# A fused attention, mixture-of-experts and dense kernel: the expert router moved into the attention stage

## The chip, the cores and the metric

The kernel runs on one core of one Trainium2 chip. The metric is device time in microseconds (us), from the start of the program on the core to its end; lower is better. Five engines run their own instruction streams and meet only at semaphores: PE (TensorE, matrix products; PEld is its weight loads), DVE (VectorE), ACT (ScalarE), POOL (GpSimd) and SP (SyncE, which here only issues DMAs). A DMA issued by SP goes through queue q1, one issued by POOL through queue q0; both are carried by the same 16 DMA engines.

## What is computed

Three layers, all in fp32. Attention over 4 batches of 8 heads (576 tokens, head width 64) with a mask that keeps scores within `tau` of the row's maximum; a router that gives each of the 2304 tokens to one of 8 experts; the expert's two products; and a dense layer pair with a softplus.

```python
scores = scale * np.matmul(q, k.transpose(0, 1, 3, 2))
thresh = np.max(scores, axis=-1, keepdims=True) - tau
attn = softmax(np.where(scores >= thresh, scores, -1e9)); x = attn @ v   # x: [2304, 512]
xn = x / (np.linalg.norm(x, axis=-1, keepdims=True) + 1e-06)
en = expert_emb / (np.linalg.norm(expert_emb, axis=-1, keepdims=True) + 1e-06)
logits = xn @ en.T / tau2
expert_idx = np.argmax(logits, axis=1)          # gate_w: softmax(logits) at expert_idx
for e in range(8):
    out[mask] = gate_w[mask, None] * (np.maximum(x[mask] @ w1[e], 0.0) @ w2[e])
y = softplus(out @ w_in) @ w_out
```

## The kernel before

Three functions, each a block of five instruction streams with a barrier between blocks: `attention`, `experts`, `last_layer`.

**Attention** is a software pipeline over 32 heads (n = 8 * batch + head). Step i works on several heads at once: POOL and ACT split q and k of head i+2 into a rounded high part and a low part (`hi`, `q_lo`, `k_lo`); PE computes the scores of heads i and i+1 (into `sc_ps`, whose row maxima DVE takes) and the transposed scores of head i-1 (`scores_T`, L236 and L237 in `st_ps`); ACT takes the exponential (L338), DVE masks it (L442, `pT`), PE multiplies by the values (`values`, L275, `out_ps`) for heads i-1 and i-2. Each step has five sub-steps k = 0..4. At k = 2 ACT writes the negated maxima (`neg_max`), POOL adds their low part (`max_lo`, L513), and at k = 3 PE transposes them (`max_T`, L286). At k = 4 PE transposes the 66 rows of the finished head i-2 (`out_T`, L303, five transposes) and ACT copies them out (`o_copy`). One step later DVE takes a reciprocal and POOL writes the normalized head to `X` and `XR` (`write_x`, L523 and L526). The second half of a head's values (k = 3 of step n+1 on) needs v of head n, which SP loads (`load_v`, L181 and L184) once the products of head n-2 are done, into one of two buffers. The first six and the last steps are written out, steps 5 to 24 are a hardware loop. SP also writes zeros over the 25 * 128 slot rows in DRAM (`slots_in`, five DMAs of 1.25 MB in steps 0 to 4, 2 KB per descriptor row), and in step 25 loads the first expert's weights into `raw[0]` and `raw[1]` (L221, L223, 2 MB each).

**Experts** starts with the router. All 18 token tiles of `X` (128 x 512) are transposed by PE (L796) and copied by ACT or DVE into `xg`; ACT or DVE sums their squares (L926, L1005); every four tiles PE multiplies by the normalized embeddings (L807) and transposes the logits back. Then DVE alone normalizes, takes the argmax, builds a one-hot `oh`; PE ranks the tokens (L839, L840); DVE forms prefix sums, the row `dest` of every token, and tables of which expert a slot belongs to. POOL splits the first expert's weights meanwhile (DMA cast L724, subtraction L710) and, once `dest` is there, scatters the 18 tiles by indirect DMA (L747). SP then loads the slots one by one (`xs`, L672 and L676), and the 25 slots are worked off: `x_T` (PE L848), `x_hi` and `x_lo` (ACT, DVE), `up` (PE L861 to L863), relu, `h_T`, `down_`. Seven warm-up products (L73) stand ahead of slot 0. While PE works on expert e, POOL prepares the weights of expert e+1 in the other half of `ring`.

**last_layer** gathers the rows by `dest`, scales them by `gate`, and does the two dense products.

The two places at which the order is decided by hand and that matter below: every engine's stream is in program order, so a wait in it holds all that is behind it; and each of the queues q0 and q1 is fed in the order in which its engine issues.

Of the kernel before, what the change touches and what calls it, by code (L numbers as in the profile page):

```python
# [4 lines left out]
F32 = mybir.dt.float32  # L5
# [7 lines left out]
P = 128  # L13
# [17 lines left out]
LOOP_FROM, LOOP_TO = 5, 25  # L31
HALF = S // 2
TILES = 2 * CH
QUARTER = KD * F1

# [38 lines left out]


def attention(nc, sem, pb, start, ident, X, XR, raw, qT, kT, v, tau, w1, w2, xs_dram):

    ar = Arena(nc, start)
# [3 lines left out]
    qhh = [ar(f"qhh{i}", [P, SP_], F32R) for i in range(4)]  # L82
    qlm = [ar(f"qlm{i}", [P, SP_], F32R) for i in range(4)]
    khl = [ar(f"khl{i}", [P, SP_], F32R) for i in range(4)]
    kh1 = [ar(f"kh1{i}", [P, SP_], F32R) for i in range(4)]
    VW = D + 2
    v1 = [ar(f"v1{i}", [P, CH, VW], F32) for i in range(2)]
    ering = [ar(f"ering{i}", [P, S], F32) for i in range(2)]
    pT = [[ar(f"pT{i}{c}", [P, S], F32) for c in range(CH)] for i in range(2)]
    oT = [ar(f"oT{i}", [VW, SP_], F32) for i in range(2)]  # L90
    os_ = [ar(f"os{i}", [P, CH, VW], F32) for i in range(2)]
    rden = [ar(f"rden{i}", [P, CH], F32) for i in range(2)]
    mx = [ar(f"mx{i}", [P, CH], F32) for i in range(2)]
    mt = ar("mt", [P, CH * P + REM], F32R)
    identr = ar("identr", [P, P], F32R)
    zeros = ar("zeros", [P, DM], F32)
# [5 lines left out]
    assert ar.at <= nc.sbuf_usable_end, ar.at  # L102
# [4 lines left out]
    tr_ps = pb("tr_ps", [P, BANK], F32)  # L107

# [9 lines left out]

    s_tau = sem("s_tau")
    s_qin = [sem(f"s_qin{i}") for i in range(2)]  # L120
# [5 lines left out]
    s_zero = sem("s_zero")  # L126
# [20 lines left out]
    s_x = sem("s_x")  # L147
# [4 lines left out]
    LEAD = 3  # L152

    def stages(eng, body):
        for i in range(-1, LOOP_FROM):
            body(i, i)
        with eng.Fori(LOOP_FROM, LOOP_TO - 3, 4) as t:
            for u in range(4):
                body(t + u, LOOP_FROM + u, loop=True)
        for i in range(LOOP_TO, HEADS + 3):  # L160
            body(i, i)

    def live(i, off, loop):
        return loop or 0 <= i + off < HEADS

    def score_pair(i, r, k):

        return (i, r, 0, k + LEAD) if k < CH - LEAD else (i + 1, r + 1, 1, k - (CH - LEAD))

    def value_half(i, r, j):  # L170

        n, j = (1, j - 6) if j >= 6 else (2, j + 4)
        return i - n, r - n, -n, j // CH, j % CH

    def load_twice(eng, dst, src, h, sem_):
        for t in range(2):
            eng.dma_start(dst[t * D:(t + 1) * D, :],
                          src[bass.ds(h, 1), :, :].rearrange("o d s -> (o d) s")).then_inc(sem_, 16)
# [1325 lines left out]
```

## Time and profile before

| | us |
|---|---|
| median of three runs | 1237.08 |
| lowest, highest | 1234.64, 1238.83 |
| the profiled execution: its time | 1243.07 |
| the profiled execution: its span | 1241.5 |
| attention (to the last write of `XR`) | 0 to 404.3 |
| router, scatter, first slot's preparation | 404.3 to 489.0 |
| 25 expert slots | 489.0 to 806 |
| last layer | 806 to 1241.5 |

All times below are microseconds from the start of the span unless they are marked ns. The span is cut by what the engines do: rows of a stretch give the busy time of each engine in it, and rows of the timeline give single instructions with the idle time ahead of them and what ended it.

### The profile page before, as it was taken

The page shows a single profiled execution, that of the slowest core. Times are in us where ns is not written, and L with a number is a line of the kernel's source. Part 1 is how long each engine was busy: PE and PEld are TensorE (multiplying, and loading weights), DVE is VectorE, ACT ScalarE, POOL GpSimd, SP SyncE. Part 2 cuts the span into 40 slices and gives each one's busy share as a digit, 9 for nine tenths or more (in the row PEclk, how much of TensorE's full clock was granted, in tenths as well). Part 3 has the DMA queues.
Part 4 walks back from the last instruction along what each step waited for, and adds up shares of the span by engine and source line. Part 5 has one row for each costly group of instructions (what it writes and reads, how often), then busy time and mean ns, then how long its engine had stood idle before and what let it go on. Part 6 is the DMA issues. An engine that isn't in the chain of part 4 may idle for free. (4 is left out here: it accounts for less than half of the span.)

```text
span 1241.5 us, 18364 instructions
## 1 busy us (share of the span) xinstructions
PE 1140.3 (92%) x5793; PEld 916.9 (74%) x5794; DVE 604.8 (49%) x995; ACT 544.9 (44%) x987; POOL 456.4 (37%) x429
## 2 busy tenths in 40 slices
PE   3999999999998723999999999979999999999997
PEld 3777877877876312788888888758878878878886
DVE  3666666666664650222222222165665565565564
ACT  2666666666664400212222222164544554544454
POOL 3333333333320534645566645523313313322222
PEclk9999999999999965999999999989999999999999
DMA  3462122222520636658767878410000000000000
GB/s 109 132 192 73 52 67 71 53 66 71 174 44 10 180 145 225 230 173 304 264 246 232 309 246 303 162 43 18 18 35 18 18 34 17 17 34 18 1 34 18
DMA packets 59278, 138.25 MB, mean 111 GB/s; under 512 B 24024, under 2 KB 24024, under 8 KB 56416
## 3 DMA queue, kind: packets, MB, share of 16 engines
q0 software_dynamic: 14464, 84.94, 20.1%
q1 hardware_dynamic: 44768, 52.73, 13.9%
q8 instruction: 25, 0.41, 0.1%
q14 instruction: 21, 0.17, 0.0%
HBM read 76.83 MB, written 22.54 MB: 80 GB/s over the span
## 5 line engine op out<-in xcount | busy, mean ns | idle before, releaser
L1237 POOL TENSOR_TENSOR gl<-rc,gh 128x512 fp32r<-128x512 f32 (+1 forms) x80 | 92.9, 1183 | 297.4 <-ACT gh L1365 297.4
L275 PE MATMUL out_ps<-pT,v 128*66 128x288 f32 x640 | 187.8, 408 | 10.9 <-DVE pT L442 10.3
L710 POOL TENSOR_TENSOR ring<-raw,ring 128x1024 f32 (+1 forms) x72 | 171.9, 2415 | 58.5 <-DMA ring<-raw 58.4
L431 DVE TENSOR_REDUCE mx<-sc_ps 128x1 f32<-128x576 f32 x160 | 121.1, 757 | 135.8 <-PE sc_ps L237 133.0
L338 ACT ACTIVATE ering<-st_ps,esc 128x576 f32<-128x576 f32 x160 | 118.6, 741 | 46.0 <-PE st_ps L237 34.8
L442 DVE SCALAR_TENSOR_TENSOR pT<-st_ps,thr,ering 128x576 f32<-128x576 f32 x160 | 128.5, 803 | 7.8 <-ACT ering L338 7.8
L1268 PE MATMUL c_h<-c_xT,ring 128*128 128x512 f32 (+2 forms) x320 | 119.7, 374 | 3.1 <-DVE c_xT L1389 3.1
L1270 PE MATMUL c_h<-c_xT,ring 128*128 128x512 f32 (+2 forms) x320 | 119.5, 373 | 0.0
L1269 PE MATMUL c_h<-c_xT,ring 128*128 128x512 f32 (+2 forms) x320 | 119.3, 373 | 0.0
L236 PE MATMUL st_ps<-qhh,khl 128*128 128x288 f32 x320 | 119.1, 388 | 0.0
L1283 PE MATMUL c_o<-ring,gh 128*128 128x512 f32 x288 | 115.2, 400 | 1.4 <-POOL gl L1237 1.4
L275 PEld LDWEIGHTS out_ps<-pT,v 128*66 128x66 f32 x640 | 84.0, 137 | 44.0 <-DVE pT L442 15.1
L1415 DVE TENSOR_SCALAR rc<-c_h 128x512 f32<-128x512 f32 (+1 forms) x80 | 51.0, 637 | 133.9 <-ACT ea L1352 132.1
L236 PE MATMUL sc_ps<-khl,qhh 128*128 128x288 f32 x320 | 96.4, 316 | 20.3 <-DVE identr L472 14.3
L1284 PE MATMUL c_o<-ring,gh 128*128 128x512 f32 x288 | 113.9, 395 | 0.0
L1285 PE MATMUL c_o<-ring,gl 128*128 128x512 f32 x288 | 113.8, 395 | 0.0
L1352 ACT ACTIVATE ea<-c_h 128x512 f32<-128x512 f32 (+1 forms) x80 | 44.4, 555 | 147.3 <-PE c_h L1270 147.3
L523 POOL TENSOR_TENSOR X<-os,rden 128x256 f32 (+1 forms) x32 | 19.6, 614 | 220.3 <-DVE rden L453 220.3
L1098 DVE TENSOR_TENSOR htl<-b_ht,hth 128x512 fp32r<-128x512 f32 x50 | 32.2, 686 | 131.3 <-ACT hth L960 131.3
L237 PE MATMUL sc_ps<-khl,qlm 128*128 128x288 f32 x320 | 91.9, 301 | 0.0
L237 PE MATMUL st_ps<-qlm,kh 128*128 128x288 f32 x320 | 89.5, 294 | 0.0
L861 PE MATMUL b_h<-ring,xth 128*128 x200 | 81.8, 409 | 2.2 <-DVE xtl L1087 1.7
(178 smaller groups left out, 2342.4 us busy)
## 6 DMA issues: line engine op xcount, KB each, us to landing
ring<-raw POOLq DMA_DIRECT2D x18, 2048.0 KB, 10.2
raw<-in_moe_w_dram POOLq DMA_DIRECT2D x14, 2048.0 KB, 9.0
q_in<-in_q_dram SPq DMA_DIRECT2D x64, 144.0 KB, 2.8
k_in<-in_k_dram SPq DMA_DIRECT2D x64, 144.0 KB, 2.8
slots_in<-zeros SPq DMA_DIRECT2D x5, 1280.0 KB, 5.9
xs<-slots_in SPq DMA_DIRECT2D x25, 256.0 KB, 5.0
slots_out<-ys SPq DMA_DIRECT2D x25, 256.0 KB, 4.3
v<-in_v_dram SPq DMA_DIRECT2D x32, 128.0 KB, 2.2
```

The lines of the kernel that those rows point to most:

```text
L236: nc.tensor.matmul(out[:, h, :], stat1[:, w], mov1[:, m], start=True, stop=False)
L237: ins = nc.tensor.matmul(out[:, h, :], stat2[:, w], mov2[:, m], start=False, stop=True)
L275: nc.tensor.matmul(out_ps[0:VW, 0:HALF], v1[rn % 2][:, c, :], pT[rn % 2][c][:, h * HALF:(h + 1) * HALF], start=c == 0, stop=c == CH - 1).t ...
L338: nc.scalar.activation(flat(ering[b]), halves(st_ps[b]), ACT.Exp, scale=esc[:, :]).then_inc(s_e, 1)
L431: nc.vector.reduce_max(mx[rn % 2][:, c:c + 1], halves(sc_ps), AX_XY).then_inc(s_max, 1)
L442: nc.vector.scalar_tensor_tensor(out=flat(pT[rn % 2][c]), in0=halves(st_ps[b]), scalar=thr[:, :], in1=flat(ering[b]), op0=ALU.is_ge, op1=A ...
L710: ins = nc.gpsimd.tensor_tensor(ring[:, bass.ds(side, 1), 2 * u + 1, w].rearrange("p o w -> p (o w)"), raw[u][:, w], ring[:, bass.ds(side, ...
L1268: nc.tensor.matmul(h_ps[fc % 2][:, 0:n], w_hi, x_hi, start=kc == 0, stop=False)
L1269: nc.tensor.matmul(h_ps[fc % 2][:, 0:n], w_hi, x_lo, start=False, stop=False)
L1270: ins = nc.tensor.matmul(h_ps[fc % 2][:, 0:n], w_lo, x_hi, start=False, stop=kc == KD - 1)
L1283: nc.tensor.matmul(o_ps[t][:, :], g_hi, w_hi, start=fc == 0, stop=False)
L1284: nc.tensor.matmul(o_ps[t][:, :], g_hi, w_lo, start=False, stop=False)
```

## The change

The router no longer has a phase of its own.

- **Logits.** `out_T` is no longer five transposes with `ident` but five fp32 products of oT (stationary) with `IE`, a 66 x 74 matrix per head: the identity in the first 66 columns, the head's 64 rows of the normalized, temperature-scaled expert embeddings in the last 8. So each head's partial logits come out beside its output. POOL scales them (`LP`), one more small operation in `write_x`.
- **Ranking per batch.** Three times inside the attention, and once behind it, DVE sums the partial logits of a batch over its heads and takes the argmax (`choose_a`, `choose_b`), PE ranks the batch's tokens (`rank`, six products of fp32r), DVE turns ranks into row numbers (`places`), ACT sums squares (`sum_squares`, one of five chunks per step) and POOL scatters five chunks, in three successive steps. The expert of a token is known then but not how many tokens an expert gets, so each expert has its own region of 2496 rows in DRAM (`rows_in`), and slots are read from computed rows.
- **Zeros.** A slot's rows beyond the last token must be finite. SP writes 7 * 128 rows of zeros in step 2, and in step 29, when three batches are placed, for every expert the next 768 rows: eight DMAs of 1.5 MB, written as 1536 descriptor rows of 1 KB each. The last batch's scatter waits for them.
- **First expert's weights.** They are loaded in step 4 (was 25) into `first[0..1]`, cast by two DMAs that POOL issues in step 5, and split by POOL in eight pieces in steps 7 to 12, 16 and 17.
- **Tables and gates.** The slot tables are made at the end of the attention's DVE stream (`tables`); gates and final slot rows (`gates`) stand at the head of the experts' DVE stream, five chunks of squares, Sqrt and Exp at the head of ACT's. 24 warm-up products stand ahead of slot 0.
- All attention steps are written out; the loop is gone.

```diff
@@ attention, SP @@
+            sp.dma_start(emb_sb[:, :], emb).then_inc(s_emb, 16)
...
+                if i == 4:
+                    sp.dma_start(first[0][:, :].rearrange("p (kc f) -> p kc f", f=F1),
+                                 w1[0].rearrange("(kc p) f -> p kc f", p=P)).then_inc(s_e0, 16)
+                    sp.dma_start(first[1][:, :].rearrange("p (kc d) -> p kc d", d=DM),
+                                 w2[0].rearrange("(kc p) d -> p kc d", p=P)).then_inc(s_e0, 16)
...
+                if i == batch_end(B - 2) + 3:
+
+                    sp.wait_ge(s_tail, 1)
+                    for e in range(E):
+                        at = sp.value_load(tail_row[0:1, e:e + 1], min_val=0, max_val=E * CAP - TAIL * P)
+                        sp.dma_start(xs_dram[bass.ds(at, TAIL * P), :].rearrange("(p s) (h d) -> p (s h) d", p=P, h=2),
+                                     zeros[:, :].unsqueeze(1).to_broadcast([P, 2 * TAIL, DM // 2])).then_inc(s_zero, 16)
@@ attention, PE @@
+                    ins = nc.tensor.matmul(tr_ps[:, c * OW:(c + 1) * OW], oT[n % 2][:, c * P:(c + 1) * P],
+                                           IE[:, n % H, :], start=True, stop=True)
...
+                    if k == 1 and batch_at(i, 2) is not None:
+                        rank(batch_at(i, 2))
@@ attention, ACT @@
+            act.wait_ge(s_emb, 16)
+            nc.scalar.activation(square[0:E, :], emb_sb[:, :], ACT.Square, accum_out=es[:, 0:1]).then_inc(s_es, 1)
+            act.wait_ge(s_es, 1)
+            nc.scalar.activation(es[:, 1:2], es[:, 0:1], ACT.Sqrt).then_inc(s_es, 1)
+            act.preload_act_table_set("exp_and_others")
@@ attention, DVE @@
+                    if k == 1 and batch_at(i, 1) is not None:
+                        choose_a(batch_at(i, 1))
+                    if k == 3 and batch_at(i, 1) is not None:
+                        choose_b(batch_at(i, 1))
+                    if k == 1 and batch_at(i, 2) is not None:
+                        places(batch_at(i, 2))
@@ attention, POOL @@
+                if i == 5:
+                    pool.wait_ge(s_e0, 32)
+                    for u in range(2):
+                        pool.dma_start(unit(2 * u), first[u][:, :]).then_inc(rt.s_cast[u], 16)
...
+            def scatter(b, chunks):
+                if b == B - 1:
+                    pool.wait_ge(s_zero, 16 * (E + 1))
@@ experts, POOL @@
+            pool.wait_ge(rt.s_scat, 16 * B * CH)
+            pool.wait_ge(rt.s_sq, B * CH)
+            load_raw(1, raw2, w2_v[1])
@@ experts, PE @@
-            warm_up(nc, h_ps[0], ring[:, 0, 0, :], 7)
+            warm_up(nc, wu_ps, ring[:, 0, 0, :], 24)
```

POOL's stream, from the last of step 5 to step 6, before. `mt` is the maxima that PE's `max_T` needs, `qlm` and `khl` are the splits of q and k; the number behind a name is its buffer.

```order
L513 TENSOR_TENSOR mt<-mx_97,mt 128x5 [waits s_mhi]
L505 TENSOR_TENSOR khl_71<-k_in_59,khl_71 64x576 [waits s_mt,s_qlo,s_khi]
L520 REGISTER_ALU [waits s_klo]
L523 ISA [waits s_rd]
L523 ISA
L523 TENSOR_TENSOR X<-os_93,rden_95 128x4x64
```

The same place of the change:

```order
L774 TENSOR_TENSOR mt<-mx_117,mt 128x5 [waits s_mhi]
L766 TENSOR_TENSOR khl_134<-k_in_75,khl_134 64x576 [waits s_mt,s_qlo,s_khi]
L817 DMA ring<-first_69 128x4096 [waits s_e0,s_klo]
L817 DMA ring<-first_70 128x4096
L789 TENSOR_TENSOR LP_88<-os_83,rden_115 128x5x8 [waits s_rd]
L791 TENSOR_TENSOR XF<-os_83,rden_115 128x4x64
L794 TENSOR_TENSOR XR<-os_83,rden_115 64x64
L752 TENSOR_TENSOR qlm_127<-q_in_72,qhh_123 128x576 [waits s_qhh]
L774 TENSOR_TENSOR mt<-mx_116,mt 128x5 [waits s_mhi]
```

Between step 5's `khl` and step 6's work POOL now waits for `s_e0`, the landing of 4 MB of weights, and issues two DMAs.

SP's stream at the end of the attention, before: the last three loads of v (heads 29, 30 and 31) stand in a row.

```order
L181 DMA v_77<-in_v_dram 128x4x64 [waits s_pv]
L184 DMA v_77<-in_v_dram 64x64
L181 DMA v_76<-in_v_dram 128x4x64 [waits s_pv]
L184 DMA v_76<-in_v_dram 64x64
L181 DMA v_77<-in_v_dram 128x4x64 [waits s_pv]
L184 DMA v_77<-in_v_dram 64x64
```

The change, the last of the eight zero DMAs and what follows, with the numbers of the rows (the first of the eight is row 197):

```order
189 L262 DMA v_78<-in_v_dram 64x64
190 L260 DMA v_79<-in_v_dram 128x4x64 [waits s_pv]
191 L262 DMA v_79<-in_v_dram 64x64
192 L260 DMA v_78<-in_v_dram 128x4x64 [waits s_pv]
193 L262 DMA v_78<-in_v_dram 64x64
194 L307 TENSOR_LOAD tail_row [waits s_tail]
195 L307 ISA x2
196 L308 ISA
197 L308 DMA rows_in<-zeros 1536x1x256
...
225 L308 DMA rows_in<-zeros 1536x1x256
226 L260 DMA v_79<-in_v_dram 128x4x64 [waits s_pv]
227 L262 DMA v_79<-in_v_dram 64x64
```

The load of v for the last head (row 226) now stands behind 12.6 MB of zeros in the same queue.

## Rows read from the trace of the kernel before

**Rows 1.** Busy time by stretch: us, each engine (instructions), granted clock, DMA share, GB/s.

```profile
60.00:400.00 340.00, 330.03 (x2031) 268.66 (x2030) 215.02 (x317) 217.11 (x401) 105.29 (x141) 1.00 0.28 80
404.30:489.00 84.70, 36.25 (x150) 18.17 (x150) 38.56 (x86) 17.70 (x40) 41.78 (x37) 0.69 0.52 171
489.00:800.00 311.00, 308.74 (x1472) 252.26 (x1472) 65.80 (x99) 68.30 (x123) 173.96 (x94) 1.00 0.73 254
```

**Rows 2.** Timeline of PE, router: start, duration, engine, line, what, [idle before <-releaser].

```profile
483.12 3.33 PE L73 MATMUL b_h<-ring 128*128 128x512 f32 x7 [30.42 <-DMA slots_in<-X,dest]
486.24 1.06 PE L848 MATMUL b_tr<-ident,xs 128*128 128x128 f32 x4
488.95 0.79 PE L861 MATMUL b_h<-ring,xth 128*128 x1 [1.66 <-DVE xtl L1087]
```

**Rows 3.** Timeline of DVE, router.

```profile
430.27 10.21 DVE L1005 CUSTOM_DVE_ANT_0 junk<-X 128x512 f32<-128x512 f32 x1
...
452.75 0.30 DVE L1046 COPY pf<-b_ht 128x144 f32<-128x144 f32 x1 [1.22 <-issue]
...
455.27 0.16 DVE L1060 TENSOR_SCALAR ti<-pf 128x8 int32<-128x8 f32 x1
455.47 0.17 DVE L1061 TENSOR_SCALAR ti<-ti 128x8 int32<-128x8 int32 x1
```

**Rows 4.** Timeline of POOL: the last head's write, one of 18 scatters.

```profile
404.05 0.28 POOL L526 TENSOR_TENSOR XR<-os,rden 64x64 f32<-64x64 f32 x1
...
460.01 0.98 POOL L747 DMA_INDIRECT slots_in<-X,dest  x1 [0.30 <-issue]
```

**Rows 5.** Timeline of ACT, router: a sum of squares and a table load.

```profile
411.02 0.61 ACT L926 ACTIVATE junk<-X 128x512 f32<-128x512 f32 x1
411.54 0.19 ACT L926 ACTIVATION_READ_ACCUMULATOR junk<-X 128x1 f32 x1
...
448.88 1.28 ACT L946 ACT_TABLE_LOAD   x1
```

**Rows 6.** Timeline of POOL, end of step 5 and step 6 of attention.

```profile
82.73 1.43 POOL L505 TENSOR_TENSOR khl<-k_in,khl 64x576 fp32r<-64x576 f32 x1 [0.17 <-POOL mt L513]
91.19 0.61 POOL L523 TENSOR_TENSOR X<-os,rden 128x256 f32 x1 [7.04 <-DVE rden L453]
```

**Rows 7.** Timeline of PE, step 6: the transposes of the maxima.

```profile
96.17 0.77 PE L286 MATMUL tr_ps<-identr,mt 128*128 128x128 f32 x4
```

**Rows 8.** SP's DMA lines: the five zero writes; landing of L223, issued at 328.4.

```profile
L218 SPq DMA_DIRECT2D slots_in<-zeros x5: 587/588/589, 29.5 to 83.9; - x5
...
DMA to landing us min/median/max: 13.2/13.2/13.2
```

**Rows 9.** Loads of q and k (L177) issued behind those weights, 326 to 345: landing.

```profile
DMA to landing us min/median/max: 5.9/8.1/12.1
```

**Rows 10.** Timeline of SP: the load of v for head 30.

```profile
373.20 0.37 SPq L181 DMA_DIRECT2D v<-in_v_dram  x1
```

**Rows 11.** Timeline of PE: head 31's first products with v, and its last five.

```profile
394.47 1.16 PE L275 MATMUL out_ps<-pT,v 128*66 128x288 f32 x4
...
399.04 2.64 PE L275 MATMUL out_ps<-pT,v 128*66 128x288 f32 x10 [0.50 <-ACT oT L362]
```

**Rows 12.** Stretches of zero writes (2 KB), queued q/k loads (2304 B), a v load (256 B).

```profile
32.00:33.00 1.00, 1.00 (x8) 0.81 (x7) 0.44 (x1) 0.90 (x2) 0.00 (x0) 1.00 1.05 389
341.60:344.60 3.00, 2.71 (x18) 2.00 (x18) 1.48 (x2) 1.60 (x4) 0.00 (x0) 1.00 1.11 214
...
95.50:96.50 1.00, 1.00 (x7) 0.63 (x6) 0.89 (x2) 0.33 (x1) 0.27 (x1) 1.00 0.56 128
```

**Rows 13.** Timeline of PE: the five transposes of a step, and the next step.

```profile
87.33 0.47 PE L303 MATMUL tr_ps<-ident,oT 66*128 66x66 f32 x5
88.10 0.70 PE L275 MATMUL out_ps<-pT,v 128*66 128x288 f32 x2 [0.30 <-DVE pT L442]
```

**Rows 14.** Timeline of ACT: the first split of q.

```profile
7.34 0.68 ACT L382 ACTIVATE qhh<-q_in 128x576 fp32r<-128x576 f32 x1 [1.43 <-DVE thr L421]
```

More of the change, by code:

```diff
@@ L80, in attention @@
+def attention(nc, sem, pb, areas, ident, XF, XR, raw, ring, first, rt, emb_en, qT, kT, v, tau, emb, moe_tau, w1, w2, xs_dram):
+    ar, ar2 = areas
+    VW = D + 2
+    OW = VW + E
     q_in = [ar(f"q_in{i}", [P, S], F32) for i in range(2)]
     k_in = [ar(f"k_in{i}", [P, S], F32) for i in range(2)]
[L82 to L85, printed above, removed]
@@ L230, in _ @@
+            next_q_k(-2)
+            stages(step)
+            sp.wait_ge(s_zero, 16 * (E + 1))
         @block.tensor
@@ new lines, in rank @@
+            def rank(b):
+                pe.wait_ge(s_oh, b + 1)
+                pe.wait_ge(s_con, CONSTS)
+                pe.wait_ge(s_o, H * (b + 1) + (2 if b < B - 1 else 0))
+                ohf = oh[:, :, :].rearrange("p c e -> p (c e)")
+                nc.tensor.matmul(rank_ps, upper[:, :], ohf, start=True, stop=False)
+                for c in range(CH):
+                    ins = nc.tensor.matmul(rank_ps[:, (c + 1) * E:(CH + 1) * E], ones[:, :],
+                                           ohf[:, 0:(CH - c) * E], start=False, stop=c == CH - 1)
+                ins.then_inc(s_rk, 1)
@@ L381, in hi, with squares @@
                     act.wait_ge(s_st, CH * (n - 3))
-                nc.scalar.activation(dst[rn % 4][0:rows, 0:S], src[rn % 2][0:rows, :], ACT.Copy).then_inc(done, 1)
-            def step(i, r, loop=False):
+                nc.scalar.activation(dst[n % 4][0:rows, 0:S], src[n % 2][0:rows, :], ACT.Copy).then_inc(done, 1)
+            def squares(i):
+                for c in range(CH):
+                    b = batch_at(i, 2 + c)
+                    if b is not None:
+                        sum_squares(nc, act, rt, XF, XR, square, b, c)
@@ L472, in _ @@
             nc.vector.tensor_copy(identr[:, :], ident[:, :]).then_inc(s_ones, 1)
-            stages(dve, step)
+            stages(step)
+            choose_a(B - 1)
+            choose_b(B - 1)
+            places(B - 1)
+            tables()
         @block.gpsimd
@@ new lines, in step @@
+            def step(i):
+                write_x(i)
+                q_lo(i)
+                max_lo(i)
+                k_lo(i)
+                if i == 0:
+                    constants()
+                split_first(i)
+                for d, chunks in ((3, (0, 1)), (4, (2, 3)), (5, (4,))):
+                    b = batch_at(i, d)
+                    if b is not None:
+                        scatter(b, chunks)
+            q_lo(-2)
+            k_lo(-2)
+            stages(step)
+            scatter(B - 1, range(CH))
```

990 lines of the change are left out of this document (516 added, 474 removed).

## The prediction

> **What bounds the kernel now.** I first read the busy times by stretch [rows 1]. In the attention (60 to 400) TensorE is busy 330 of 340 us at the full clock: it is the bound, and it has about 3% to give away. In the expert slots (489 to 800) it is busy 309 of 311 us. Between them lie 84.7 us in which it is busy 36 us at a mean granted clock of 0.69, and where no engine is busy half the time: a chain of dependences. So I went along the timelines. The last head is written at 404.05 + 0.28 = 404.33 [rows 4]; the first product of slot 0 starts at 488.95 [rows 2]. These **84.6 us** are router, scatter and preparation of slot 0. Within them DVE's sum of squares takes 10.21 us beside POOL's weight split, 15 times its normal length [rows 3], and after the ranking PE waits 30.42 us for 18 scatters of 0.98 us each with 0.30 us of idle between them [rows 2, 4]. In the attention the question is what TensorE's stream waits for, so there I read POOL, SP and the DMAs beside it.
>
> **What replaces the router phase.** I follow the new chain from 404.33, by durations of the old one.
> - DVE's `choose` can start when the partial logits are written, some 0.6 us ahead of 404.33. Six operations: small ones come at 0.20 us pitch (0.16 plus the semaphore [rows 3]), the reduction over 320 elements is put at 0.5. End 405.3.
> - PE's ranking: in the old router DVE idled 1.22 us over the same exchange [rows 3]; with the start 1.4. End 406.7.
> - `places`, five operations: 407.7. Five scatters at 1.28 [rows 4] and the hand-over: 414.4. The barrier, 0.5 as after 404.33: 414.9.
> - Now two chains run. ACT sums five chunks of squares at 0.71 each (0.61 at 411.02, its read ends at 411.73) plus 0.05 of semaphore, loads the Sqrt table, 1.28 [rows 5], and DVE and ACT do the gates (some 16 small operations, 4 us) before DVE reaches `x_lo`: slot 0 could start at 424.4. PE meanwhile issues 24 warm-ups. Seven took 3.33 us at the low clock [rows 2], 0.45 each; all 24 would take 10.7 us, and if the clock rises after 7 us, 8.7 us. Then x_T, x_hi and x_lo, 2.0 us: between 424.4 and 427.6. I take **425.6**.
>
> So 84.6 becomes 21.3: **-63.3 us**. Before, the 24 products of slot 0 ran partly at the low clock; the first is 0.79 long. I count 1.4 us for that: **-1.4**. The tables (13 small DVE operations, 2.6 us) lie beside the scatters at no cost; were they late by their whole length, that would still end at the barrier. The second expert's weights are loaded only behind the barrier (`raw[1]` holds the tokens until then). Load, cast and split end some 40 us behind it; expert 0 fills three slots of 12.4 us (311 us for 25 [rows 1]) from 425.6 on, so they are covered for their first product, with some 20 us to spare.
>
> **What the attention pays.** Here each added piece meets a stream that is full.
> - *Start.* One DMA more ahead of q (0.6) and two more table loads on ACT, before the first split. That split waited 1.43 us for DVE [rows 14], which hides one of them: **+1.2** (0 to 2.5).
> - *`out_T`.* Five transposes take 0.47 us with the last one's tail, one instruction each at about 0.06 us pitch; an fp32 product is two instructions (five products are ten in 2.64 us, 288 columns each at 0.25) [rows 11, 13]. Ten instructions of 74 columns at that rate per column take 0.65 instead of 0.31 us. Behind them stood an idle of 0.30 us for DVE's mask [rows 13], which hides most of it: 0.1 us in 31 heads, **+3**; nothing at best, 0.35 in each head, 11, if the bubble moves on. The Trainium skill ("TensorE: Matmul & The Clock Gate", Terms) says that the transpose mode is four times faster for FP32, which speaks against this edit; the rows show a factor of two per column. What the other factor would give is rival 3.
> - *Router work.* Per batch 11 DVE operations in the gaps of a stream that is busy 63%: about 1 us each time, three times, **+3** (0 to 7); `rank` on PE **+1**; ACT's 15 squares of 0.71 us, in a stream busy 64% [rows 1]: **+2** (0 to 7). POOL's `LP` and the eight splits come behind the step's last operation; POOL idles 7.04 us there [rows 6]: nothing.
> - *POOL waits for the first weights.* The loads go out at 83.9, where the last of the five zero writes was. In step 25 the second of the same two DMAs landed 13.2 us after its issue [rows 8], which here is 0.6 later: 97.7. POOL's stream in step 5 ends at 84.2 and now waits there, issues two casts (1.4), then does step 6: write, q split, maxima, some 3.1 us [rows 6]. PE gets the maxima at 102.2; it took them at 96.17 [rows 7]. Nothing else in the stream can go ahead: **+6**, plus 1 for a clock that falls (0 to 9).
> - *v of the last head.* This is the dearest term. SP issues v of head 30 at 373.20 [rows 10], and one step later v of head 31, which PE uses at 394.47 [rows 11]. Now eight zero DMAs stand between the two, 12.6 MB. That q1 is served in order is shown by the q and k loads issued behind the weights: they took 5.9 to 12.1 us to land, the longest as long as the weights took [rows 8, 9]. Rate: 2 KB pieces run at 389 GB/s with all engines busy, 84 ns each; 256 B pieces at 128/0.56 = 229 GB/s, 18 ns each [rows 12]. A line through both gives 46 ns for 1 KB, so 12288 pieces on 16 engines take 35.6 us (32 by the 2 KB rate, 55 by the 256 B rate). With first bytes at 375.9 (an estimate: the two v issues and 1.8 us), 1.7 us for scatters that share the engines, and 1.3 for v itself, v lands at 414.5: PE stalls **20 us** at head 31's second half, plus 2 for the clock. The last batch's scatter waits for these zeros too, but they are down by then.
>
> **The sum.** 1.2 + 3 + 3 + 1 + 2 + 7 + 22 = 39.2 us paid, 64.7 gained: **-25.5 us**. The profiled execution took 1243.07 us (span 1241.5), so its like would be 1217.6; it lay 6 above the median. On the median, 1237.08 - 25.5 = **1212 us**.
>
> **Rivals.**
> 1. *The last v doesn't wait.* If pieces of later DMAs slip past the zeros, PE goes on, but the last scatter still waits for the zeros (413, against 407.7): +5 in place of 22. 1194 us. Against it stands [rows 9]. 13%.
> 2. *The attention absorbs less.* If `choose`, `places` and the squares each push TensorE's stream by their whole length (some 3 + 3.5 us a batch) and `out_T` by its 0.35 us a head, that is 17 to 20 us more: 1229 to 1232. For it: the full TensorE stream [rows 1]. DVE operations with two SBUF inputs were held up while POOL worked: 10.21 us for one of 0.7 [rows 3]. `choose` and `places` have such operations, and in steps 11 and 12 a weight split of POOL stands beside them. Against it: TensorE reached its 97% with POOL's splits of q and k beside DVE. The Trainium skill ("SBUF — State Buffer", SBUF: two separate sides) says that DVE and GpSimd hold the shared port for a whole instruction and the other fully blocks; the 10.21 us agree. 11%.
> 3. *`out_T` costs four transposes.* If 74 fp32 columns cost four times a transpose's (0.06 for 66) and not twice, a head's five products take 1.4 us, of which the bubble hides 0.3 to 0.4: 0.7 us in 31 heads, 1231. The value products' two instructions speak against it [rows 11]. This is what the page's factor would do here. 4%.
> 4. *The zeros are slower, and the change loses.* If a 1 KB piece costs what a 2 KB piece costs (84 ns), they take 64.5 us and v stalls 49: 1241. The queued q and k pieces of 2304 B ran at 214 GB/s with busy engines, 172 ns each [rows 12]; at that price 132 us, and about 1308. The sign turns at 79 ns a piece, slower by over 0.3% from 84 ns on. Against it: the 18 ns of a 256 B piece. 9%.
> 5. *POOL and v both cost little, or the gates end sooner:* 1185 to 1200. 6%. That the router phase stays is excluded by the code's order.
>
> **Chances.** My forecast, 1200 to 1224, has 57%: rivals 2 and 3 stay faster too, but for their last microsecond. About 0.3% (3.7 us) is what a measurement can tell here. Faster by more: 57 + 13 + 13 + 6 = 0.89; within: 0.04; slower: 0.07. The range takes rival 1 below and rivals 2 and 3 above: 1190 to 1234.
>
> **What would show it.** In the new profile: a TensorE wait of some 6 us at `max_T` in step 6 with POOL's stream empty ahead of it; a wait of some 20 us for the DMA of v at head 31, with the DMA share near 1 and 350 GB/s; from the last `XR` write to the first product of slot 0 some 21 us; `out_T` in ten instructions a head with hardly longer steps. Wrong would be: steps longer by over 0.3 us throughout, v landing ahead of the zeros, or a wait for weights at the third slot boundary.

## The result and the profile after

The changed kernel takes **1233.43 us** (median of 20 runs, 1231.96 to 1234.56), the kernel before 1237.47 (20 runs, 1234.31 to 1241.67): ratio 0.9966, 95% interval 0.9955 to 0.9977. A second comparison on another occasion gave 0.9938 (0.991 to 0.9965): 1232.78 against 1240.5, so it is the kernel before whose median moved. The change gains 4 to 8 us. I had forecast 1212 us; the direction was right, the size was not.

The profiled execution took 1232.68 us (span 1230.8), against 1243.07 (1241.5) before. The stretches around the removed phase, as windows of the changed kernel (columns: length, busy time of PE, weight loads, DVE, ACT, POOL with counts, granted clock, DMA share, GB/s):

```profile
390.00:451.00 61.00, 35.69 (x199) 27.12 (x197) 17.91 (x29) 18.25 (x38) 8.70 (x20) 0.83 0.68 222
451.00:474.00 23.00, 9.68 (x35) 7.81 (x35) 9.05 (x41) 7.33 (x15) 6.35 (x8) 0.63 0.36 113
```

The second row answers to the 84.7 us of [rows 1]: router and scatter are down to 23 us. The first shows where much of it went: TensorE is busy 36 of the last 61 us of the attention; in the kernel before it was busy 56 of its last 61 (343 to 404).

| stretch | before | after | difference | forecast |
|---|---|---|---|---|
| start to the last `XR` write | 404.3 | 451.0 | +46.7 | +39.2 |
| from there to slot 0's first product | 84.6 | 22.9 | -61.7 | -63.3 |
| slot 0 to the first product of the last layer | 333.0 | 333.8 | +0.7 | -1.4 |
| from there to the end | 419.5 | 423.1 | +3.6 | 0 |
| sum | 1241.5 | 1230.8 | -10.7 | -25.5 |

**The two stalls** that the forecast named stand in the TensorE waits of the changed kernel (what waited, on what: us in total, times, longest):

```profile
PE out_ps L360 <- DMA v<-in_v_dram: 21.6, 1, 21.6
PE tr_ps L376 <- POOL mt L774: 6.4, 1, 6.4
```

SP's own issues show the first (start, us, line, what). Eight zero DMAs stand between v of head 30 and v of head 31, and their issue alone holds SP for 30.66 us; in the before kernel the two loads are one step apart [rows 10]:

```profile
394.66 0.52 SPq L262 DMA_DIRECT2D v<-in_v_dram  x1
396.46 30.66 SPq L308 DMA_DIRECT2D rows_in<-zeros  x8
427.16 4.54 SPq L260 DMA_DIRECT2D v<-in_v_dram  x1
431.74 1.38 SPq L262 DMA_DIRECT2D v<-in_v_dram  x1
```

POOL shows the second (timeline, steps 5 and 6). It stands 15 us at the first expert's weights, and everything of step 6 follows in one go. From one write of the maxima to the next it takes 20.6 us, where before the change this step took 11.6 like any other [rows 6, 7]:

```profile
84.77 0.20 POOL L774 TENSOR_TENSOR mt<-mx,mt 128x5 fp32r<-128x5 f32 x1 [0.59 <-ACT mt L463]
...
101.58 1.35 POOL L817 DMA_DIRECT2D ring<-first  x2 [15.01 <-DMA first<-in_moe_w_dram]
...
105.39 0.19 POOL L774 TENSOR_TENSOR mt<-mx,mt 128x5 fp32r<-128x5 f32 x1
```

**The steady cost.** A step of the attention is 11.61 us before (between POOL's writes of `mt`) and 11.85 to 11.93 after, in every step from the third on but for the stalled one and the three with `rank`. TensorE's timeline of one head shows why. `out_T` fills 206.45 to 207.52, 1.07 us, and nothing idles behind it; before it was 0.47 and an idle of 0.30 [rows 13], 0.30 less in all:

```profile
206.45 1.23 PE L394 MATMUL tr_ps<-IE,oT 66*128 66x74 f32 x10
207.52 0.65 PE L360 MATMUL out_ps<-pT,v 128*66 128x288 f32 x2
```

The three steps with `rank` take 12.8 us. Its six products hold TensorE for 0.80 us, and TensorE waits for nobody in them:

```profile
175.13 0.40 PE L412 MATMUL tr_ps<-oh,upper 128*128 128x48 f32 x1
175.37 0.70 PE L414 MATMUL tr_ps<-oh,ones_sq 128*128 128x40 f32 x5
175.93 0.38 PE L321 MATMUL st_ps<-qhh,khl 128*128 128x288 f32 x1
```

**The new tail**, TensorE's timeline from the last ranking to slot 0, answers to [rows 2]:

```profile
452.18 0.41 PE L412 MATMUL tr_ps<-oh,upper 128*128 128x48 f32 x1 [3.06 <-DVE oh L625]
452.41 1.21 PE L414 MATMUL tr_ps<-oh,ones_sq 128*128 128x40 f32 x5
464.35 7.75 PE L75 MATMUL b_wu<-ring 128*128 128x512 f32 x24 [10.73 <-PEq L265]
471.94 0.60 PE L1039 MATMUL b_tr<-ident,xs 128*128 128x128 f32 x4
473.95 0.50 PE L1055 MATMUL b_h<-ring,xth 128*128 128x512 f32 x1 [1.41 <-DVE xtl L1208]
```

The chain is the forecast one. The last scatter is issued at 460.49 until 461.39 and the barrier opens at 464.35, 3.0 us later and not 0.5. The scatter lands 2.6 us after its issue, near 463.1, so a barrier that waits for the landing fits; no run tests it. The clock is at its low level (granted 0.50) until some 4 us into the warm-ups. Behind the barrier the warm-ups end at 472.1 and ACT's squares and DVE's gates, beside them, at 473.0.

### The profile page after: what moved, and what is told of

It reads as the page before. It is cut to its first block and busy times, and to the rows that moved or that the text cites. A ratio compares the mean times of both kernels' runs of the same rounds, so it can differ in the third digit from the quotient of the medians.

```text
span 1230.8 us, 17795 instructions
## 1 busy us (share of the span) xinstructions
PE 1146.4 (93%) x5864; PEld 937.6 (76%) x5865; DVE 585.5 (48%) x991; ACT 545.1 (44%) x997; POOL 466.2 (38%) x476
## 5 line engine op out<-in xcount | busy, mean ns | idle before, releaser
L360 PE MATMUL out_ps<-pT,v 128*66 128x288 f32 x640 | 189.2, 411 | 23.5 <-DMA v<-in_v_dram 21.6
L977 POOL TENSOR_TENSOR ring<-raw,ring 128x1024 f32 (+1 forms) x64 | 151.1, 2395 | 46.9 <-DMA ring<-raw 46.8
L579 DVE SCALAR_TENSOR_TENSOR pT<-st_ps,thr,ering 128x576 f32<-128x576 f32 x160 | 128.6, 803 | 30.4 <-ACT ering L455 30.4
L360 PEld LDWEIGHTS out_ps<-pT,v 128*66 128x66 f32 x640 | 84.4, 139 | 55.4 <-issue 23.2
L1388 PE MATMUL c_h<-c_xT,ring 128*128 128x512 f32 (+2 forms) x320 | 120.8, 377 | 3.1 <-DVE c_xT L1509 3.1
L1389 PE MATMUL c_h<-c_xT,ring 128*128 128x512 f32 (+2 forms) x320 | 120.7, 377 | 0.0
L1390 PE MATMUL c_h<-c_xT,ring 128*128 128x512 f32 (+2 forms) x320 | 119.8, 374 | 0.0
L1403 PE MATMUL c_o<-ring,gh 128*128 128x512 f32 x288 | 115.4, 401 | 1.3 <-POOL gl L1357 1.3
L1405 PE MATMUL c_o<-ring,gl 128*128 128x512 f32 x288 | 114.0, 396 | 0.0
L1079 PE MATMUL b_y<-ring,hth 128*128 x200 | 81.9, 410 | 1.9 <-DVE htl L1219 1.9
L789 POOL TENSOR_TENSOR LP<-os,rden 128x40 f32<-128x40 f32 x32 | 8.2, 255 | 198.3 <-DVE rden L591 198.2
## 6 DMA issues: line engine op xcount, KB each, us to landing
ring<-raw POOLq DMA_DIRECT2D x16, 2048.0 KB, 10.7
rows_in<-zeros SPq DMA_DIRECT2D x8, 1536.0 KB, 13.2
```

Of the source, the lines that this page charges most:

```text
L360: nc.tensor.matmul(out_ps[0:VW, 0:HALF], v1[n % 2][:, c, :], pT[n % 2][c][:, h * HALF:(h + 1) * HALF], start=c == 0, stop=c == CH - 1).the ...
L579: nc.vector.scalar_tensor_tensor(out=flat(pT[n % 2][c]), in0=halves(st_ps[t % 2]), scalar=thr[:, :], in1=flat(ering[t % 2]), op0=ALU.is_ge ...
L977: ins = nc.gpsimd.tensor_tensor(ring[:, bass.ds(side, 1), 2 * u + 1, w].rearrange("p o w -> p (o w)"), raw[u][:, w], ring[:, bass.ds(side, ...
L1388: nc.tensor.matmul(h_ps[fc % 2][:, 0:n], w_hi, x_hi, start=kc == 0, stop=False)
L1389: nc.tensor.matmul(h_ps[fc % 2][:, 0:n], w_hi, x_lo, start=False, stop=False)
L1390: ins = nc.tensor.matmul(h_ps[fc % 2][:, 0:n], w_lo, x_hi, start=False, stop=kc == KD - 1)
```

## Experiments

Medians of 4 to 10 runs (experiment 4: one execution), with the ratio to the kernel before run beside them. The edits are against the changed kernel unless said otherwise. The kernel before had medians of 1240.5 us beside experiments 1, 2, 5 and 6, 1241.24 beside 3, 7 and 8, 1241.4 beside 4, 9 and 10, and 1237.29 beside the last run of 11.

**1. The changed kernel again.** 

> The changed kernel once more, as it is, beside the kernel before on the same chip, as the base for the runs that follow. If the profiled execution of before was merely a long one of its kind, the ratio to before is again 0.9966 and the last layer takes the same 423 us from its first product to the end (419.5 in the profile of before). If the 3.6 us that the last layer took longer belong to the code and not to the execution, they are there again.

Measured: 1232.78 us, ratio 0.9938 and not 0.9966. The last layer took 422.8 us again (1233.5 - 810.7), so the 3 us belong to the code. The base for what follows is 1232.8 to 1233.4.

**2. The zeros behind v.**

```diff
-                if i == batch_end(B - 2) + 3:
+                if i == batch_end(B - 2) + 4:
```

> The eight zero DMAs are issued one step later, behind the load of v for head 31, nothing else changed. Theory (that v stood behind 12.6 MB in one queue): the wait of 21.6 us at head 31 is gone and the last write of the attention ends at 426.5 instead of 451.0. But the zeros now run from about 408 to 444, and the last scatters, ready at 431, wait for them: slot 0 starts near 462 instead of 474, so 12 us faster than the changed kernel (1221.5). Rival (the 16 engines are full, so v is slow wherever it stands, or the stall only names v): a wait of 10 us or more stays at head 31, and the time stays within 3 us of 1233.

Measured: 1223.37 us (0.9869). No wait for v is left; v of head 31 is issued at 405.8 and the zeros behind it:

```profile
406.19 0.52 SPq L262 DMA_DIRECT2D v<-in_v_dram  x1
407.98 28.85 SPq L308 DMA_DIRECT2D rows_in<-zeros  x8
```

And the last scatters now wait for the zeros, in POOL's timeline of the same kernel:

```profile
446.73 1.02 POOL L806 DMA_INDIRECT rows_in<-XF,place  x1 [18.80 <-DMA rows_in<-zeros]
```

The wait is gone as the theory has it, and 9.4 us are gained where 12 were expected: the zeros landed at 446.7, not 444, 38.7 us after the first issue (40.4 in the changed kernel, where the last of the eight, issued at 423.5, lands 13.4 us later). The rival is not excluded by this run. By the trace's records of single pieces v's 576 pieces moved from 406.8 to 408.0, and the first piece of zeros at 409.3, so v never met full engines here. Experiment 9 decides that. In the changed kernel the same records have v's pieces from 435.4 to 437.1 and the last piece of zeros ending at 436.5: v came last, in the order of the queue.

**3. The zeros spread over three steps.**

```diff
+    TAIL_AT = {2: (0, 1, 2), 3: (3, 4, 5), 4: (6, 7)}
-                if i == batch_end(B - 2) + 3:
+                if i - batch_end(B - 2) in TAIL_AT:
-                    for e in range(E):
+                    for e in TAIL_AT[i - batch_end(B - 2)]:
```

> The eight zero DMAs are spread: three one step earlier (behind the load of v for head 29), three where all eight were, two one step later. Theory (v stood behind the bytes that were in the queue ahead of it, 4.5 us each DMA): three DMAs are 13.4 us, which a load of v issued 12 us ahead of its use almost waits out, so no wait over 3 us at heads 30 and 31; all zeros are down by 421, ahead of the last scatters (431), and slot 0 starts near 450: 24 us faster than the changed kernel, 1209. Rival (each load of v is held by whatever zeros share the 16 engines with it): waits of 5 us or more at heads 29 to 31, and no more gain than the 9.4 us of the run with all eight behind v.

Measured: 1213.81 us (0.9788), 19 us gained of the 24. One wait was left, of 3.3 us at head 31:

```profile
PE out_ps L361 <- DMA v<-in_v_dram: 3.3, 1, 3.3
```

It cost its length and no more. The last ranking starts at 432.88 against 429.10 in experiment 2's kernel, 3.8 us later, of which 0.6 were there at step 31 already. The granted clock stays at 1.00 through and behind this wait.

**4. The zeros in 512-byte pieces.** The tile `zeros` is half as wide and the pattern twice as long.

> The changed kernel with the zeros written from a tile half as wide, in pieces of 512 B instead of 1 KB, the same 12.6 MB. If the time goes by bytes alone, v of head 31 is waited for as long as before, 21.5 us. By the line through the rates of 256 B and 2 KB pieces (18 and 84 ns), 512 B take 27 ns and the zeros 41.5 us: 27 to 28 us of wait. If each piece has the same price, 46 ns, they take 71 us and the wait is 56 us.

Measured, in one execution: 1238.83 us, and this wait:

```profile
PE out_ps L360 <- DMA v<-in_v_dram: 28.3, 1, 28.3
```

6.7 us more, close to the line through two rates (27 to 28 us), and neither of the two simpler rules. The records of single pieces agree: a median of 27 ns for 512 B and of 48 ns for 1 KB, so between 256 B and 2 KB a piece has a fixed part and a part by its bytes.

**5. POOL's wait for the weights one step later.**

```diff
-            SPLITS = {7: (0, 0), 8: (0, 1), 9: (0, 2), 10: (0, 3), 11: (1, 0), 12: (1, 1), 16: (1, 2), 17: (1, 3)}
+            SPLITS = {8: (0, 0), 9: (0, 1), 10: (0, 2), 11: (0, 3), 12: (1, 0), 16: (1, 1), 17: (1, 2), 18: (1, 3)}
-                if i == 5:
+                if i == 6:
                     pool.wait_ge(s_e0, 32)
```

> POOL waits for the first expert's weights and issues the two casts at the end of step 6 instead of step 5; the eight splits move to steps 8 to 12 and 16 to 18. Theory (TensorE waited 6.4 us at max_T of step 6 only because POOL stood at the weights): that wait is gone and the steps before step 7 take their common 11.9 us, 8.7 us less with the low clock behind the wait: 1224.7. Rival (POOL has no room, the wait moves to step 7 or the later splits collide with the scatters of steps 13 to 15): a wait of 3 us or more stands elsewhere, and the gain is under 4 us.

Measured: 1223.99 us (0.9863), 8.8 us gained. TensorE's stall is gone and nothing takes its place. POOL still stands 4.4 us at the weights, but behind the work that TensorE needs. Its `mt` writes of steps 5, 6 and 7 are 11.9 us apart:

```profile
84.60 0.20 POOL L774 TENSOR_TENSOR mt<-mx,mt 128x5 fp32r<-128x5 f32 x1 [0.60 <-ACT mt L463]
96.47 0.20 POOL L774 TENSOR_TENSOR mt<-mx,mt 128x5 fp32r<-128x5 f32 x1 [0.62 <-ACT mt L463]
108.36 0.20 POOL L774 TENSOR_TENSOR mt<-mx,mt 128x5 fp32r<-128x5 f32 x1 [0.66 <-ACT mt L463]
```

**6. What an `out_T` instruction costs.**

```diff
-                    ins = nc.tensor.matmul(tr_ps[:, c * OW:(c + 1) * OW], oT[n % 2][:, c * P:(c + 1) * P],
-                                           IE[:, n % H, :], start=True, stop=True)
+                    nc.tensor.transpose(tr_ps[:, c * OW:c * OW + VW], oT[n % 2][:, c * P:(c + 1) * P],
+                                        ident[0:VW, 0:VW])
+                    ins = nc.tensor.matmul(tr_ps[:, c * OW + VW:(c + 1) * OW], oT[n % 2][:, c * P:(c + 1) * P],
+                                           IE[:, n % H, VW:OW], start=True, stop=True)
```

> out_T in two parts: per chunk a transpose of 66 columns as before the change, and an fp32 product (two instructions) for the 8 logit columns alone. Same outputs. Theory (the ten instructions took 1.07 us a head because each loads a stationary operand of 128 columns, about 0.1 us, whatever it moves): fifteen instructions take 1.5 us a head, 0.43 us more in 31 heads, 13 us slower than the changed kernel (1246). Rival (the cost goes by the columns moved, 0.87 ns each as in the value products): transposes 0.3 to 0.47 and 80 columns of product 0.07 us, 0.5 us less a head, hidden only in part, so 8 us faster or more (1225).

Measured: 1244.74 us (1.0032), 12 us slower than the changed kernel. TensorE's timeline of one chunk and the next:

```profile
210.35 0.34 PE L396 MATMUL tr_ps<-IE,oT 66*128 66x8 f32 x2
210.54 0.26 PE L394 MATMUL tr_ps<-ident,oT 66*128 66x66 f32 x1
210.64 0.34 PE L396 MATMUL tr_ps<-IE,oT 66*128 66x8 f32 x2
```

Two instructions that move 8 columns take 0.19 us, 0.10 each; of 74 columns each took 0.11. So the columns moved do not set the price, and the rival, columns times 0.87 ns, is out by a factor of ten. What the two forms share is the stationary operand of 128 columns that each instruction loads anew. But its size alone is not the price either: the five transposes before the change load the same 66 x 128 operand and came at 0.06 us each [rows 13]. The weight loads of the two kinds differ in the trace (ns, least, median and most; before, then after):

```profile
L303 PEld LDWEIGHTS tr_ps<-ident,oT x160: 139/142/145, 52.3 to 402.4; 66*128 66x128 f32 x160
L394 PEld LDWEIGHTS tr_ps<-IE,oT x320: 187/192/211, 53.9 to 448.8; 66*128 66x128 f32 x160
```

That the load is what takes the 0.1 us fits these rows; the runs show it only as a price that the moved columns do not change.

**7. The place of the weights' tile.** Listing the addresses of the tiles showed that the change's new tables leave `ring`, the weights of slots and last layer, at 96800, an odd multiple of 32 bytes; before it was at 95296, a multiple of 64.

```diff
+        ar.at = (ar.at + 63) // 64 * 64
         ring_at = ar.at
```

> The tile that holds the weights is placed 32 bytes higher, so that it starts at a multiple of 64 bytes as it did before the change (the new tables ahead of it had left it at an odd multiple of 32). Nothing else changed. Theory (the placement costs TensorE 1% on a product of 512 columns): the last layer takes 419.5 us from its first product to the end, not 422.7, and the time falls by 3 us or more. Rival (the 3.2 us come from elsewhere, the code's length or the execution): 422.7 again and the same time.

Measured: 1228.53 us (0.9901, interval 0.9863 to 0.9939). From the last layer's first product (L1388, first start) to the end it is 1226.7 - 806.7 = 420.0 us. The same difference is 422.4 to 423.1 in five profiles of kernels with `ring` at 96800 (the changed kernel twice, experiments 2, 3 and 5), and 419.2 to 419.9 in the four of the kernel before. Experiments 8, 9 and 10, with the tile moved, have 419.3 to 419.9 too. So some 2.5 to 3 us lie in 32 bytes of placement. The trace says in which products. In those of the first dense product `ring` is the stationary operand; the changed kernel, then this one (ns):

```profile
L1388 PE MATMUL c_h<-c_xT,ring x320: 278/394/795, 807.7 to 1218.0; 128*128 128x512 f32 x64, 128*128 x64, 128*128 128x256 f32 x32
L1388 PE MATMUL c_h<-c_xT,ring x320: 278/389/796, 806.7 to 1214.0; 128*128 128x512 f32 x64, 128*128 x64, 128*128 128x256 f32 x32
```

The next line, L1389, has medians of 396 and 392 ns and L1390 of 392 and 394; by the means of 128x512 (397, 398 and 393 against 393, 392 and 395) a set of three is 8 ns longer at the odd place, some 2.6 us in 320 sets. The second dense product, which moves `ring` (L1403 to L1405), has equal means in both, 400, 396 and 396. The slots move it too (`xth` is stationary there), and show nothing: 333.6 us here, 333.8 in the changed kernel. Why a stationary operand's place costs time, no run shows. The further fall of the median, to 4 us, is within what two occasions differ by.

**8. Three edits together** (3, 5 and 7). 

> Together: the zeros spread over three steps, POOL's wait for the first weights and its casts one step later, and the weights' tile at a multiple of 64 bytes. If the three are separate mechanisms, the gains add: 24 + 8.8 + 3 us off the changed kernel's 1233, 1197. If the first two are partly the same (TensorE's clock, or one hides behind the other), 1203 or more.

Measured: 1201.25 us (0.9682, interval 0.9645 to 0.9718). The edits' own gains, 19.0 + 8.8 + 2.8 to 4.3, lead to 1201 to 1202: they add, as separate mechanisms would.

**9. The zeros as 3, 2 and 3.** The table of experiment 3 becomes `{2: (0, 1, 2), 3: (3, 4), 4: (5, 6, 7)}`. 

> As the combined kernel, with the zeros spread 3, 2 and 3 instead of 3, 3 and 2. If v of head 31 waits for the bytes queued ahead of it, one DMA less in front takes 4.5 us off, and the wait of 3.2 us at head 31 is gone; the zeros end near 425, ahead of the last scatters (428): 1198. If the wait has another cause it stays.

Measured: 1195.9 us (0.9653, interval 0.9627 to 0.9678). The wait is gone and the gain is 5.3 us. This decides between the queue and the full engines: by the same records v of head 31 moves its pieces from 403.2 to 404.6, right behind the two zero DMAs ahead of it in the queue and ahead of the three behind it, and TensorE doesn't wait, with the DMA share at 1.04 and above. By the last rankings (424.73 and 419.54) it is 5.2: 3.2 of the wait, 0.4 by which this kernel is ahead at step 31 already, and 1.6 behind the wait. In experiment 8's kernel the granted clock is 0.50 from 411 to 414, behind the wait; in experiment 3's, with a wait as long, it stayed at 1.00 and the wait cost only its length. Stretches of both, right behind the wait, experiment 8's first:

```profile
412.00:413.00 1.00, 1.00 (x5) 0.86 (x5) 0.00 (x0) 0.12 (x1) 0.00 (x0) 0.50 1.04 360
420.00:422.00 2.00, 1.86 (x10) 1.42 (x11) 0.00 (x0) 0.12 (x1) 0.00 (x0) 1.00 1.05 355
```

Experiment 9 also prices the whole stall. The last ranking starts at 452.18 in the changed kernel and at 419.54 here, 32.6 us earlier; 9.4 of them are there at step 31 already, ahead of the stall (405.56 against 396.16). That leaves 23.2 us for a wait of 21.6. Behind it the granted clock is 0.50 until about 441: from the products that waited to `out_T` it is 4.25 us, where it is 2.50 at the full clock in experiment 3's kernel. That accounts for the rest.

**10. Slot 0 prepared ahead of the barrier**, on top of 9.

```diff
             rank(B - 1)
+            warm_up(nc, out_ps, unit(0), 30)
...
             stages(step)
+            for c in range(CH):
+                sum_squares(nc, act, rt, XF, XR, square, B - 1, c)
...
-            warm_up(nc, wu_ps, ring[:, 0, 0, :], 24)
+            warm_up(nc, wu_ps, ring[:, 0, 0, :], 8)
...
-            for c in range(CH):
-                sum_squares(nc, act, rt, XF, XR, square, B - 1, c)
```

> As best2, and the preparation of slot 0 moved ahead of the barrier: ACT sums the last batch's five squares at the end of the attention, where it idled 14.7 us, and TensorE runs 30 warm-up products while it waits for the scatters, 8 behind the barrier instead of 24. Theory (behind the barrier 8 us of warm-ups and 6.5 us of squares, table load and gates ran side by side, both on the path): slot 0 starts 5.5 us behind the barrier instead of 9.8, at the full clock: 4 us faster than best2, 1194. Rival (the table loads and gates alone bind, or the warm-ups delay the barrier): 1 us or less.

Measured: **1191.51 us**, ratio 0.9618 (0.9593 to 0.9643), 4.4 us better than 9. Slot 0 starts 5.5 us behind the barrier:

```profile
421.36 9.02 PE L75 MATMUL out_ps<-ring 128*128 128x512 f32 x30
432.21 3.60 PE L75 MATMUL b_wu<-ring 128*128 128x512 f32 x8 [1.83 <-PEq L266]
...
437.71 0.50 PE L1059 MATMUL b_h<-ring,xth 128*128 128x512 f32 x1 [1.41 <-DVE xtl L1210]
```

Eight warm-ups still took 3.6 us, the low clock's pitch: the granted clock was 1.00 from 426 to the barrier, the 1.8 us of idle included, and 0.55 in the 4 us behind it. So slot 0's first product came when expected, but its preparation did not run at the full clock. This is the best version I found, some 41 us under the changed kernel.

**11. Where the kernel before spreads.** Its runs lie between 1234 and 1246 us, those of the changed kernel between 1231.5 and 1235.4. Three more profiles of it:

> The kernel before, profiled once more. In the first profile it took 1243 us where its median was 1237, and its runs spread over 1234 to 1245 while those of the changed kernel stay within 4 us. Theory: the spread lies in the router phase (84.6 us from the last write of the attention to slot 0, the only stretch where it is bound by waits of DVE and POOL on each other); an execution of 1237 would show some 78 there. Rival: the spread is in the slots or the last layer, and the router phase is 84 to 85 us again.

> The kernel before, profiled a third time. Its first two profiles, of 1243 and 1241 us, differ in the router phase by 3.5 us (84.6 and 81.1) and in every other stretch by 1.2 us or less. Theory: the router phase is what varies; an execution near 1235 shows 75 to 78 us there. Rival: it is 81 to 85 again and another stretch is shorter.

> The kernel before, profiled a fourth time, in the hope of an execution near 1235. Theory: a shorter execution has its shorter stretch in the router phase (under 80 us); rival: elsewhere.

| profile of before | time | attention | router phase | slots | last layer |
|---|---|---|---|---|---|
| first | 1243.07 | 404.3 | 84.6 | 333.0 | 419.5 |
| second | 1241.29 | 404.9 | 81.1 | 333.8 | 419.9 |
| third | 1239.81 | 404.4 | 82.5 | 332.2 | 419.2 |
| fourth | 1237.00 | 405.6 | 76.8 | 333.8 | 419.3 |

The router phase varies by 7.8 us, the others by 1.6 at most. From POOL's first scatter to slot 0 it is 30.2 to 30.4 us in all four (the scatters start at 458.65, 455.76, 456.56 and 451.97), so the difference lies ahead of them, and what they wait for is DVE's `dest`. In the fourth profile no sum of squares of DVE is above 1.9 us; in the third one is held for 8.57 and in the first one for 10.21 [rows 3]. DVE's timeline of the third, and of the fourth at the same place (a different operation is caught there, and for less):

```profile
433.41 8.57 DVE L1005 CUSTOM_DVE_ANT_0 junk<-X 128x512 f32<-128x512 f32 x1
```

```profile
437.47 4.55 DVE L1025 TENSOR_SCALAR rn<-nrm 128x18 f32<-128x18 f32 x1 [3.57 <-ACT nrm L943]
```

In all four POOL's second weight split runs there (9.3 us for its four parts). I then tried to take the collision away in the kernel before:

```diff
             cast(1, 0, 0)
+            pool.wait_ge(s_ssd, TT // 2)
             split(0, 0, 0)
```

> The kernel before with one wait more: in the router phase POOL starts the split of the first expert's weights only when DVE has summed its nine chunks of squares. Nothing is left out. Theory (the spread of the kernel before, 1234 to 1246, comes from how long POOL's splits hold up DVE's sums of squares, 5.98 + 10.21 us in one profile, 8.86 and 8.57 in the others): no sum of squares takes over 2 us, the scatters start near 449 instead of 455.5, the median is about 1234, and its runs lie within 4 us of each other. Rival (the spread is in the slots or in TensorE's clock elsewhere): the runs still spread over 8 us or more, whatever the median.

Measured: 1246.66 us, ratio 1.0064 (1.0042 to 1.0085), and runs from 1243.4 to 1251.4. My expectation was wrong. The sums of squares are free, but the splits now stand beside the ranking, and an operation of DVE that took 0.31 us takes 9.79, from 0.4 us ahead of POOL's four parts of a split to 0.2 us behind them:

```profile
445.99 9.79 DVE L1038 TENSOR_TENSOR key<-key,down 128x144 f32<-128x144 f32 x1
446.38 9.23 POOL L710 TENSOR_TENSOR ring<-raw,ring 128x1024 fp32r<-128x1024 f32 x4
```

The collision moved to a worse place, and the spread of 8 us stayed. That DVE is held up for as long as POOL's split runs is shown by this, since the split was moved and the hold-up moved with it. Each of the four parts is an instruction of its own, 2.3 us, so DVE waited through all four and not only through the one under way. That it is the cause of the spread, or of all of it, is not shown, since no version without the collision was run.

## Why the prediction missed

On the medians the gain was 4.0 us where I had 25.5. Two steps failed in kind: the base, where I carried the surplus of one execution over to a kernel without the phase that made it, and the price of `out_T`, which I took by the columns moved. The last layer I had put at nothing, and DVE's and ACT's router work, which cost nothing, at 5 us. The other terms had the right mechanism and a wrong size. The 21.5 us between, by the forecast's own steps:

- **The base: 6.7 us, a wrong inference.** I took the sum against a profiled execution 6 us above its median and carried the 6 us over ("its like would be 1217.6; it lay 6 above the median"). But the surplus lay in the router phase, which the change removes. A fourth profile, at the median, had 76.8 us there and not 84.6. Removing the phase removes its surplus too, and the changed kernel has no like that is 6 us long: its profile lay 0.75 under its median, which is the rest of the 6.7.
- **v of the last head: 23 us against 22.** Wait, its cause and its rate were right: from the first zero DMA (396.46) to v's products (437.69) are 41.2 us, where the forecast had some 40 from issue to landing. Experiments 2, 3, 4 and 9 show it from four sides. One thing the forecast did not have: SP itself stood in the issues of the zeros, so the load of v was not issued until 427.16, and half of TensorE's wait lies ahead of that. Rival 1 falls.
- **POOL's wait: 9.0 us against 7** (the write of the maxima in step 31 at 405.56 in the changed kernel, at 396.57 in experiment 5's; 8.8 by the medians). The mechanism was right. The weights landed near 101, not at 97.7: the second load was issued at 86.94, 2.4 us later than I had it, since the steps ahead of it were longer already, and it took 14.0 us and not 13.2. Behind the wait of 6.4 us the granted clock is 0.50 until 110, 2.6 us where I had 1.
- **`out_T`: 8.4 us against 3.** This step's rule was wrong. I priced an instruction by its moved columns (0.065 us); by experiment 6 it costs 0.10 to 0.11 us whether it moves 8 or 74. The value products of [rows 11] move 288 columns and load 66, so they could not show it, and the transposes of [rows 13], 0.06 us each with the same stationary operand, would have misled the other way. 1.07 us instead of 0.65 used up the idle of 0.30, and each of 31 heads became 0.27 us longer. Rival 3 named the right place with the wrong rule; the Trainium skill's factor of four ("TensorE: Matmul & The Clock Gate", Terms) would have given 0.7 us a head, and the trace has 0.27 and no cost by column. As a ratio it was nearer than mine all the same: 1.07 us for the five products is 3.4 times the five transposes at 0.06, where I had two.
- **`rank`: 2.8 us against 1**, 0.9 in each of three steps. I had put the 1 down without a working; its six products, each with 128 columns to load, take 0.80 us.
- **DVE's router work and ACT's squares: 0 against 5.** I had put 3 and 2 us. TensorE waits for neither in the three steps. One of DVE's operations (`key<-key,down`) took 0.97 us in one of them where it takes 0.20 elsewhere, and DVE's idle absorbed it. Rival 2 falls.
- **Start: 1.5 against 1.2** (0.4 at the first product, the rest by the second write of the maxima), and 1.8 us more at the last heads, where the longer `out_T` has no other product behind it.
- **The router phase: 22.9 against 21.3.** The barrier opens 3.0 us behind the last scatter's issue, where I had 0.5. The two parallel chains were right, and the warm-ups took 7.75 us where I had 8.7.
- **Slots and last layer: +4.3 against -1.4.** 2.5 to 3 us of it are the 32 bytes of experiment 7, which the diff shows only with the tiles' addresses worked out. Slot 0 itself was 1.3 us shorter, as forecast, but the slots as a whole were not; what took that back, no run shows.

The attention paid 46.7 us, the forecast 39.2. The range, 1190 to 1234, held the time at its upper edge by luck: it reached that far only for rivals 2 and 3, which proved wrong.

## What to carry to other kernels

Taking a serial phase out of a program is worth its length on the median, not in the one execution that was profiled: where a phase contains two engines that block each other, profile it more than once first. Where work is folded into a stream that is 97% full, price each instruction by what it loads as well as by what it moves, and look at what each queue has behind a large transfer: here 23 of the 47 us lost were one small load behind 12.6 MB, and 9 one wait placed a step too early. Both were mended by moving them a step or splitting them. Where to matters: all eight zeros one step later only moved the wait to the scatters, while 3, 2 and 3 left no wait.

## What the runs showed of the hardware

- The issue of a write DMA can be held back: the first two of eight zero DMAs took SP 0.6 us each, the others 2.4 to 3.9, 30.66 us together (39.1 with 512-byte pieces). So whatever SP issues next is late twice, in the issue and in the queue. What holds the issue, a full queue or another thing, no view shows.
- Pieces of 256 B, 512 B, 1 KB and 2 KB took 18, 27, 48 and 84 ns on one of 16 engines, within 2 ns of one line.
- An fp32 product's instruction on a stationary operand of 66 x 128 costs 0.10 us at 8 columns and 0.11 at 74; a transpose with the same stationary operand, five in a row, 0.06.
- The weights' tile at an odd multiple of 32 bytes cost the last layer 2.5 to 3 us of 420, in the products that have it as their stationary operand; where it is the moving operand, in the slots too, nothing.
- A wait of TensorE of 21.6 us cost 23.2, one of 6.4 cost 9.0, and one of 3.2 us cost 4.8 (the rankings of experiments 8 and 9 are 5.2 apart, 0.4 of it from ahead of the wait); behind all three the granted clock was 0.50 for 3 to 5 us. One of 3.3 us (experiment 3) cost 3.2: the clock did not fall.
- Four parts of a split on POOL, 9.2 to 9.3 us together, held one operation of DVE for 8.6 to 10.2 us that takes 0.3 or 0.7 alone, in four of five profiles; in the fifth for 4.6.
